# A two-layer token MLP behind a 7-tap mix: weight splits moved in the first phase, and another order of the last matmuls

## What was changed

In the first phase the high parts of weight pieces 7 and 8 and the first tap of the remaining channels of block 1 (`tap0(0)`) go on ScalarE from ahead of the relu of chunk 4 to between the square of chunk 3 and the rounding of chunk 2. On VectorE the scaling of the taps goes to chunk 2, the low part of piece 7 ahead of `low` of chunk 2, and the mix steps go behind the product of chunk 4 and behind piece 9. `down_last` is written anew: chunks 14 and 15 both go down in matmuls of 128 rows, batch 0 in full first, then the remaining channels of batch 1 and its main channels last; it has as many passes of 512 columns as before. The store of the remaining channels of batch 1 goes from ScalarE's queue to SyncE's, ahead of the last main store.

```diff
@@ -311,6 +311,8 @@
             sp.dma_start(out[0:P, 0, last], res[:, 0, :]).then_inc(stored, 16)
             sp.wait_ge(rem_drained, 2 * NB)
             sp.dma_start(out[P:D, 0, last], res_rem[:, 0, :]).then_inc(stored, 16)
+            sp.wait_ge(rem_drained, 2 * NB + 1)
+            sp.dma_start(out[P:D, 1, last], res_rem[:, 1, :]).then_inc(stored, 16)
             sp.wait_ge(acc_drained, 2 * NB + 1)
             sp.dma_start(out[0:P, 1, last], res[:, 1, :]).then_inc(stored, 16)
...
@@ -513,8 +515,8 @@
             e = {n: [] for n in range(CH)}
             w = lambda n: lambda: weights_hi(0, n)
             phase(0, None, 0, 0, blk=0, extras=e,
-                  between={1: [w(5), w(6)]},
-                  early={4: [w(7), w(8), lambda: tap0(0)], 6: [w(9), w(10)], 8: [w(11), lambda: tap0(1)],
+                  between={1: [w(5), w(6)], 3: [w(7), w(8), lambda: tap0(0)]},
+                  early={6: [w(9), w(10)], 8: [w(11), lambda: tap0(1)],
                          10: [lambda: round_mixed_rem(1, X1, None)], 14: [lambda: round_mixed(1, X1, None)]})
...
@@ -547,8 +549,6 @@
                 nc.scalar.activation(fold[:, t, :], acc_rem[REM:P, t, :], ACT.Copy).then_inc(fold_ready, 1)
                 act.wait_ge(main_summed, t + 1)
                 nc.scalar.activation(res[:, t, :], acc[:, t, :], ACT.Copy).then_inc(acc_drained, 1)
-            act.wait_ge(rem_drained, 2 * NB + 1)
-            act.dma_start(out[P:D, 1, (NB - 1) * T:NB * T], res_rem[:, 1, :]).then_inc(stored, 16)
...
@@ -713,6 +713,8 @@
                         second(S0 + 1, 1)
                     if j == 3 and layer == 0 and opening(blk):
                         second(S0 + 2, 0)
+                    for f in (between or {}).get(j, ()):
+                        f()
                     if j % 2:
                         low(layer, S0 + j - 1, 0, (x_hi[1], x_lo[1]) if ends and j == CH - 1 else None)
                     elif layer == 0 and two and not (opening(blk) and j <= 2):
@@ -775,13 +777,14 @@
...
@@ -775,13 +777,14 @@
             w = lambda n: lambda: weights_lo(0, n)
             m = lambda part, k: lambda: mix_second(part, k)
             e = {1: [w(3)],
-                 4: [scale_taps, w(7), w(8), m(0, 1)],
-                 6: [m(0, 2), m(0, 3), m(0, 4), w(9)],
+                 4: [w(8)],
+                 6: [w(9), m(0, 2), m(0, 3), m(0, 4)],
                  8: [w(10), m(0, 5), m(0, 6), m(1, 1)],
                  10: [lambda: low_mixed_rem(1, X1), m(1, 2), m(1, 3)],
                  12: [m(1, 4), m(1, 5), m(1, 6)],
                  14: [w(11), lambda: low_mixed(1, X1)]}
-            phase(0, None, 0, 0, blk=0, early=e, extras={2: [w(5), w(6)]})
+            phase(0, None, 0, 0, blk=0, early=e, between={3: [w(7)]},
+                  extras={2: [w(5), w(6), scale_taps], 4: [m(0, 1)]})
...
@@ -958,44 +961,44 @@
 
             def down_last(layer, S):
 
-                j = CH - 2
...
+                def part(j, hi, lo):
+                    both = dn_rem[layer][:, j].rearrange("p a d -> p (a d)")
+                    return both, dn_hi[layer][:, j, :], dn_lo[layer][:, j, :], hi, lo
+
+                both_a, up_a, low_a, hi_a, lo_a = part(CH - 2, x_hi[1], x_lo[1])
+                both_b, up_b, low_b, hi_b, lo_b = part(CH - 1, g_hi[0], g_lo[0])
+
+                def main(w, v, t, stop=False):
+                    return nc.tensor.matmul(acc[:, t, :], w, v[:, t, :], start=False, stop=stop)
+
+                def rem(w, v, t, stop=False):
+                    return nc.tensor.matmul(acc_rem[:, t, :], w, v[:, t, :], start=False, stop=stop)
+
+                pe.wait_ge(hi_ready, S + 1)
+                main(up_a, hi_a, 0)
+                main(low_a, hi_a, 0)
+                rem(both_a, hi_a, 0)
+                pe.wait_ge(lo_ready, S + 1)
+                main(up_a, lo_a, 0)
+                rem(both_a, lo_a, 0)
                 pe.wait_ge(hi_ready, S + 2)
+                main(up_b, hi_b, 0)
+                main(low_b, hi_b, 0)
+                rem(both_b, hi_b, 0)
                 pe.wait_ge(lo_ready, S + 2)
-                pe.wait_ge(g_used, S + 1)
-                for t in range(B):
-                    for n, v in enumerate((hi, lo)):
-                        last = nc.tensor.matmul(acc_rem[:, t, :], both, v[:, t, :], start=False, stop=(n == 1))
-                    last.then_inc(rem_summed, 1)
-                    if t == 0:
-                        pe.wait_ge(main_step, S + 2)
-                    for n, (w, v) in enumerate(main):
-                        last = nc.tensor.matmul(acc[:, t, :], w, v[:, t, :], start=False, stop=(n == 2))
-                    last.then_inc(main_summed, 1)
+                rem(both_b, lo_b, 0, True).then_inc(rem_summed, 1)
+                main(up_b, lo_b, 0, True).then_inc(main_summed, 1)
+
+                rem(both_a, hi_a, 1)
+                rem(both_a, lo_a, 1)
+                rem(both_b, hi_b, 1)
+                rem(both_b, lo_b, 1, True).then_inc(rem_summed, 1)
+                main(up_a, hi_a, 1)
+                main(low_a, hi_a, 1)
+                main(up_a, lo_a, 1)
+                main(up_b, hi_b, 1)
+                main(low_b, hi_b, 1)
+                main(up_b, lo_b, 1, True).then_inc(main_summed, 1)
```

More of the change, by code:

```diff
@@ L697, in weights_lo, with phase @@
                                             ALU.subtract).then_inc((w1_lo_done, w2_lo_done)[layer], 1)
-            def phase(layer, before, S0, P0, blk=None, blk_before=None, early=None, extras=None, ends=False):
+            def phase(layer, before, S0, P0, blk=None, blk_before=None, early=None, between=None, extras=None, ends=False):
                 for j in range(CH):
```

## The computation

```python
def _attn_ref(x, weight):                    # x: 2 x 4096 x 192, weight: 8 heads x 7 taps
    w = weight - np.max(weight, axis=-1, keepdims=True)
    w = np.exp(w)
    w = w / (np.sum(w, axis=-1, keepdims=True) + 1e-09)
    ...
    out = np.einsum('hk,bskhg->bshg', w, x_unf)      # causal mix of 7 neighbouring tokens
def _moe_ref(x, w_in, w_out):                # w_in: 192 x 2048, w_out: 2048 x 192
    h = x @ w_in
    g = np.where(h >= 1, h, np.where(h <= -1, 0.0, (h + 1) ** 2 / 4))
    return g @ w_out
def _moe2_ref(x, w_in, w_out, s, b):         # second layer, same sizes
    r = np.maximum(x @ w_in, 0.0)
    return (s * (r * r) + b) @ w_out
```

## Where the time went without the edit

| | us |
|---|---|
| time, median of 3 runs (lowest to highest) | 1126.63 (1126.63 to 1127.68) |
| time of the profiled execution | 1127.26 |
| span of its profile | 1125.3 |
| TensorE (PE) busy | 1117.8 (99%) |
| VectorE (DVE) busy | 858.7 (76%) |
| ScalarE (ACT) busy | 692.0 (61%) |
| PE waiting for DVE in the stretch 10 to 60 us | 1.6, in 2 waits, longest 1.2 |

### Profiler output for the unedited kernel

The page is one execution under the profiler, slowest core; times in us unless marked ns, Lnnn a source line. Parts: engine busy times, 40 slices in busy tenths (PEclk is TensorE's granted clock), DMA queues, the critical chain, the costliest instruction groups (busy, mean ns, idle before and its releaser), DMA issues.

```text
span 1125.3 us, 22857 instructions
## 1 busy us (share of the span) xinstructions
PE 1117.8 (99%) x9728; PEld 917.3 (82%) x9728; DVE 858.7 (76%) x778; ACT 692.0 (61%) x691; POOL 3.4 (0%) x16
## 2 busy tenths in 40 slices
PE   9999999999999999999999999999999999999998
PEld 5788888888888888888888888888888888888886
DVE  8998888677787877877788677787777877666665
ACT  6877765576555756556655666556655566665544
POOL 1000000000000000000000000000000000000000
PEclk9999999999999999999999999999999999999999
DMA  5121100000000000000000100001000000000000
GB/s 159 29 67 52 44 1 1 30 29 1 1 1 29 29 1 1 1 29 29 1 1 1 39 20 1 1 10 49 1 1 1 1 29 1 1 1 1 29 1 29
DMA packets 13044, 21.30 MB, mean 19 GB/s; under 512 B 1184, under 2 KB 5792, under 8 KB 12960
## 3 DMA queue, kind: packets, MB, share of 16 engines
q1 hardware_dynamic: 12800, 19.86, 6.0%
q10 hardware_dynamic: 96, 0.13, 0.0%
q0 software_dynamic: 64, 0.00, 0.0%
HBM read 13.70 MB, written 6.29 MB: 18 GB/s over the span
## 4 chain that ended last, share of the span: by engine, by line
PE 97%; DVE 1%; ACT 1%; issue 0%; DMA 0%; SPq 0%; ACTq 0%
PE acc L940 30%; PE h L834 30%; PE acc_rem L951 20%; PE h L847 15%; PE acc L1095 1%; DVE g L581 0%; ACT r L357 0%; DVE g L561 0%; DVE g L569 0%; DMA xraw_rem<-in_x 0%; PE acc L980 0%; DVE g_lo L593 0%; ACT shared L547 0%; ACT r L365 0%; ACT g_hi L379 0%
## 5 line engine op out<-in xcount | busy, mean ns | idle before, releaser
L572 DVE SCALAR_TENSOR_TENSOR g<-r,scale,h 128x1024 f32<-128x1024 f32 x128 | 161.9, 1278 | 94.2 <-ACT r L360 94.2
L381 ACT ACTIVATE g_hi<-g,shift 128x1024 fp32r<-128x1024 f32 x127 | 146.4, 1153 | 114.2 <-PE acc_rem L951 104.9
L357 ACT ACTIVATE r<-h,half 128x1024 f32<-128x1024 f32 x126 | 136.0, 1113 | 113.9 <-PE h L847 113.7
L360 ACT ACTIVATE r<-h 128x1024 f32<-128x1024 f32 x128 | 127.4, 1025 | 127.0 <-PE h L847 123.5
L940 PE MATMUL acc<-g_hi,dn_lo 64*128 64x512 f32 x1012 | 197.1, 386 | 0.0
L951 PE MATMUL acc_rem<-g_hi,dn_rem 64*128 64x512 f32 x1012 | 197.1, 386 | 0.0
L951 PE MATMUL acc_rem<-g_lo,dn_rem 64*128 64x512 f32 x1012 | 197.1, 386 | 0.0
L940 PE MATMUL acc<-g_lo,dn_hi 64*128 64x512 f32 x1012 | 197.1, 386 | 0.0
L940 PE MATMUL acc<-g_hi,dn_hi 64*128 64x512 f32 x1012 | 197.1, 386 | 0.0
L834 PE MATMUL h<-x_rem,up_rem_hi 64*128 64x512 f32 x1008 | 196.3, 386 | 0.0
L596 DVE SCALAR_TENSOR_TENSOR g_lo<-g,shift,g_hi 128x1024 fp32r<-128x1024 f32 x127 | 162.7, 1281 | 34.9 <-ACT g_hi L381 34.9
(11 more groups left out here) (174 smaller groups left out, 1377.6 us busy)
## 6 DMA issues: line engine op xcount, KB each, us to landing
xraw<-in_x SPq DMA_DIRECT2D x7, 518.0 KB, 4.3
out<-res SPq DMA_DIRECT2D x7, 512.0 KB, 3.2
stage<-in_moe_w_out SPq DMA_DIRECT2D x6, 384.0 KB, 3.7
xraw_rem<-in_x SPq DMA_DIRECT2D x14, 129.5 KB, 4.0
out<-res_rem SPq DMA_DIRECT2D x7, 256.0 KB, 3.6
stage<-in_moe_w_in SPq DMA_DIRECT2D x6, 256.0 KB, 4.6
stage<-in_moe_w_in SPq DMA_DIRECT2D x2, 512.0 KB, 5.6
xraw<-in_x SPq DMA_DIRECT2D x2, 256.0 KB, 3.0
```

Of the source, the lines that this page charges most:

```text
L357: nc.scalar.activation(r[k][:], h[k][:], ACT.Relu, scale=0.5, bias=half[:, 0:1]).then_inc(r_ready if two else relu_done[k], 1)
L360: nc.scalar.activation(r[k][:], h[k][:], ACT.Relu).then_inc(r_ready, 1)
L381: nc.scalar.activation(dst[:], g[k][:], ACT.Identity, bias=shift[:, 0:1]).then_inc(hi_ready, 1)
L572: nc.vector.scalar_tensor_tensor(g[k][:], r[k][:], scale[:, 0:1], h[k][:], ALU.mult, ALU.mult).then_inc(h_used, 1)
```

## On the chip

The edit hardly moved the run time (-0.18%).

| | before | after |
|---|---|---|
| time, median of 22 runs each | 1127.24 (1126.59 to 1127.97) | 1125.18 (1124.49 to 1126.28) |
| span of the profiled execution | 1125.3 | 1122.6 |

The ratio of the times is 0.9982, with a 95% interval of 0.9976 to 0.9988: 2.06 us or 0.18% faster. The profiled execution of after took 1124.62 us.

What follows compares the result with a forecast made beforehand. The prediction took TensorE to bound the kernel, busy nearly all of the span. From 1126.6 us it took 1.5 for the first phase and 0.5 for the end, giving about 1124.6 us, range 1123.8 to 1126.3.

Steps and rivals of the forecast that it cites:

- The relu of chunk 4 near 33.5 instead of 35.31, 1.8 us earlier: First phase, ScalarE: with about 2.5 us of work moved into its idle gap, chunk 4's product is there 1.8 us earlier.
- First phase worth 1.5 us: First phase, TensorE: nearly all of the 1.63 us of waits for chunks 4 and 5 goes, leaving 1.5 us gain.
- Chunk 2's low part 0.3 us later because piece 7's stands ahead of it; TensorE waits 0.1 to 0.2 us: First phase, VectorE: the price of the new order, chunk 2's low part ending about 0.3 us later, perhaps felt by TensorE.
- VectorE comes forward as much and TensorE is not held up later: After the first phase: VectorE, almost fully busy, comes forward by as much by filling its own idle time.
- The end worth 0.5 us: Drain behind the last matmul: last store issued at about the same moment, landing 2.1 instead of 2.7 us; 0.5 counted.
- The passes take the same time: End of the kernel: the matmuls are as many passes as before and take the same time.
- The way to slower: weight piece 7 or 8 lands late and ScalarE waits for it: First phase: a late load ahead of chunk 2's rounding starves TensorE, about 1129.2 us; chance of slower 0.03.

## Afterwards

### Why the prediction was right

The forecast was 2.0 us less (1126.6 to 1124.6), most likely within 0.2%; measured were 2.06 us less, 0.18%, with before at 1127.24 over 22 runs instead of 1126.63 over three. Part of the closeness is luck: by the profiles the first phase gave 0.21 us more than its term and the end 0.09 us less. The main cause is the first phase. TensorE projects a chunk up only when VectorE's product of the chunk two before has freed the buffer. Chunk 4's relu on ScalarE, which that product needs, no longer stands behind two weight pieces and a tap; they fill most of the 2.52 us in which ScalarE had idled, and TensorE's waits of 1.20 and 0.43 us for the products of chunks 4 and 5 go. With the first phase changed alone, the stretch from the first down-projection to chunk 8 took 21.96 us instead of 23.63, and nothing of it was lost in the following 1072.6 us. It takes VectorE's new order too: with only that put back the same stretch took 22.62 us, so 0.70 of the 1.71 us depend on it.

- **The relu of chunk 4 near 33.5 instead of 35.31, 1.8 us earlier.** It began at 32.96 in an execution whose head, all that lies before the second group of `down_first`, was 0.58 us shorter, so 1.77 us earlier against the head. Right.
- **First phase worth 1.5 us.** It was 1.71. The step was mis-sized because the forecast took TensorE's idle time, 1.63 us, as what the waits cost. The two waits cost more: the starts of neighbouring passes (matmuls of 512 columns, the 64-row ones in pairs) were 1.58 us apart (37.24 to 38.82) and 0.82 us (40.09 to 40.91) where back-to-back ones are 0.23 apart, and after each wait the first pass took 0.34 us to the next. That makes 1.35 + 0.59 + 2 x 0.11 = 2.16 us. The changed kernel keeps 0.13 + 0.08 + 2 x 0.11 = 0.43 of it, and the difference is 1.73.
- **Chunk 2's low part 0.3 us later because piece 7's stands ahead of it; TensorE waits 0.1 to 0.2 us.** The sizes were right (0.26 us and 0.13 us), the cause was not. With piece 7's low part behind it again, chunk 2's started at the same time (31.67 against 31.64 us) and TensorE's wait stayed. Piece 7 fits into 1.1 us in which VectorE waited for ScalarE's rounding. The 0.26 us agree with the scaling of the taps, which now stands ahead of chunk 3's product on VectorE (27.90 to 28.16): that product starts 0.25 us later against the head than before, and the rounding on ScalarE, which is released by VectorE, 0.26 us later. That the scaling is the cause was not tried by itself, since the tap on ScalarE needs it early.
- **VectorE comes forward as much and TensorE is not held up later.** Right: chunk 4's product starts 1.75 us earlier against the head (35.21 against 37.54), and the middle between chunk 8 and the last matmul took 1072.63 us in both. What the forecast left out is how much of the gain needs VectorE's own reordering: with it undone chunk 4's product started 1.5 us later.
- **The end worth 0.5 us.** It was 0.41, from two terms that were off in opposite ways. The last issue, taken to come at about the same moment, came 0.14 us sooner after the last matmul (1.11 us instead of 1.25). The time from there to the end, taken to be 0.6 us shorter, was 0.27 us shorter (2.87 instead of 3.14): the forecast took 2.1 us to landing for the last main store, the median of two, and it had 2.5, with the remaining store, issued only 0.52 us ahead of it, still under way. The reason was too simple too. The tail, from the start of the last matmul to the end, was 4.61 us with that store back on ScalarE's queue, 4.68 with the old matmul order and the store on SyncE's queue, 4.39 before, and only both together gave 3.98. The order makes the remaining sum ready before the main drain ends (VectorE starts it at 1118.50, ScalarE the main one at 1119.04), and in that order the stores land sooner from one queue (2.5 and 2.4 us) than from two (3.1 and 2.9). The 4.61 and the 4.68 are one execution each.
- **The passes take the same time.** Right: from the last pass of the code before `down_last` to the last matmul it is 4.78 us in both (1116.13 to 1120.91, 1113.84 to 1118.62). The change from 64-row to 128-row matmuls shows once in either, as a start distance of 0.32 us, at 1118.72 before and at 1114.16 after, and 0.33 us to the next start. The Trainium skill, "TensorEngine Tiling (Array Packing)", Key Properties, says that switching the tiling mode drains TensorE. The trace agrees with a pause there: 0.32 instead of 0.23 us, and the sum stays the same wherever the switch stands.
- **The way to slower: weight piece 7 or 8 lands late and ScalarE waits for it.** It did not happen: piece 7's high part starts at 27.66 right behind the square of chunk 3, and the only idle time of ScalarE ahead of the rounding, 0.40 us, ends with VectorE's product.

### What to carry to other kernels

Read what a wait of a pipelined engine costs from the distance of the starts around it, less that of back-to-back ones, and add the slower restart; the idle time of the profile was 1.63 us where 2.16 were lost. Work that must be done anyway goes where its queue idles for a neighbour, but look at both queues of the chain: moving it on ScalarE alone gave 1.01 of 1.71 us. Here, at the end of the kernel, the order in which sums become ready and the queue that stores them were one decision; either half alone made the tail 0.2 to 0.3 us longer, both together 0.4 us shorter.

### What the runs showed of the hardware

**Two stores at once.** The last two stores, 256 and 128 KB, had 2.5 and 2.4 us to landing when they came from one queue 0.52 us apart, and 3.1 and 2.9 from two queues 0.44 us apart. Before, from two queues only 0.10 us apart, they had 2.2 and 2.7, so it is not the second queue alone; what made the difference stays open. The Trainium skill, "DMA: Bandwidth & Descriptors", Issuing engines are not separate DMA queues, says that transfers started on different engines run on the same 16 DMA engines and interleave. The 3.1 and 2.9 us go with that, as a queue of its own made neither store faster; the 2.2 us of before show that two queues need not slow the main store. The single-queue figure is the steadier one: from the last issue to the end of the span it was 2.87 to 2.94 us in all four kernels that end so, and 3.14, 3.16 and 3.57 with two queues.

**The head varies.** The seven spans differ in their head by 1.56 us (24.07 to 25.63), in code that is the same in all. The first twelve matmuls of the mix start at 4.46 us and take 7.19 us in after; with the first phase changed alone they start at 4.77 and take 8.48 us. In stretches of 1 us, after first, then that kernel (busy us and, in brackets, instructions started, of PE, PEld, DVE, ACT and POOL; then granted clock, DMA share, GB/s):

```profile
7.00:8.00 1.00, 1.00 (x2) 0.34 (x1) 0.96 (x2) 0.68 (x3) 0.00 (x0) 1.00 0.56 150
8.00:9.00 1.00, 1.00 (x4) 0.51 (x3) 0.96 (x2) 0.20 (x1) 0.00 (x0) 1.00 0.70 174
```

```profile
9.00:10.00 1.00, 1.00 (x2) 0.34 (x1) 1.00 (x3) 0.42 (x1) 0.00 (x0) 1.00 1.10 387
```

TensorE starts two matmuls in a microsecond at first and four later, from 8 us on in after, while with the first phase alone it still starts two at 9 us; the granted clock reads 1.00 in every row. The Trainium skill, "TensorE: Matmul & The Clock Gate", What's actually happening, says that TensorE starts cold at half its clock and that the number of slow matmuls at a kernel's start differs from run to run. The rates in these rows would go with that, but no row shows the clock falling or rising, so the cause stays open. The head has to be taken off before profiled spans are compared: before and the kernel with the end changed alone have spans of 1125.3 and 1125.5 us, and without the head 1100.65 and 1100.26, which differ by the tail alone.
